# Second layer of a fused attention and MoE kernel: sums of x on VectorE, the ramp squared on ScalarE

**Profile.** One profiled execution on the slowest core, in us unless ns is written; L12 is line 12 of the kernel. 1 busy time (PEld: TensorE's weight loads), 2 busy tenths in 40 slices (PEclk: granted clock), 3 DMA queues, 4 the chain that ended last, 5 costly groups with the idle time before them and its releaser, 6 DMA issues.

```text
span 1700.8 us, 22876 instructions
## 1 busy us (share of the span) xinstructions
PE 1676.8 (99%) x8438; PEld 1431.2 (84%) x8438; DVE 984.0 (58%) x1588; ACT 565.0 (33%) x1039; POOL 290.4 (17%) x393
## 2 busy tenths in 40 slices
PE   8999999999999999999999999999999999999999
PEld 6788888888888888888888898889889889889888
DVE  6666455464454544644354777656656656656664
ACT  3433222222222222222234444334334334334332
POOL 4513012011020020200024663200200200200000
PEclk9999999999999999999999999999999999999999
DMA  6432112021121121210214534544544544544541
GB/s 177 119 78 84 27 52 55 7 65 41 38 62 38 24 52 38 64 32 13 87 44 133 209 142 136 181 118 123 178 120 119 187 119 122 180 118 120 153 118 63
DMA packets 166767, 163.02 MB, mean 96 GB/s; under 512 B 86080, under 2 KB 102464, under 8 KB 166656
## 3 DMA queue, kind: packets, MB, share of 16 engines
q1 hardware_dynamic: 161136, 143.46, 30.1%
q0 software_dynamic: 5520, 18.09, 2.8%
HBM read 127.93 MB, written 33.55 MB: 95 GB/s over the span
## 4 chain that ended last, share of the span: by engine, by line
PE 93%; DVE 3%; issue 1%; DMA 1%; ACT 1%; SPq 0%; POOL 0%; DVEq 0%; ACTq 0%
PE y_banks L722 8%; PE y_banks L724 8%; PE y_banks L723 8%; PE h_ps L703 8%; PE h_ps L704 8%; PE h_ps L708 7%; PE h_ps L756 7%; PE h_ps L759 7%; PE h_ps L757 7%; PE y_banks L784 5%; PE y_banks L782 5%; PE y_banks L786 5%; PE a_banks L786 2%; PE a_banks L784 2%; PE a_banks L782 2%; PE a_banks L649 2%
## 5 line engine op out<-in xcount | busy, mean ns | idle before, releaser
L930 DVE TENSOR_TENSOR act_buf<-h_ps,act_buf 128x512 f32<-128x512 f32 x144 | 99.5, 691 | 353.9 <-ACT act_buf L1138 353.9
L1138 ACT ACTIVATE act_buf<-h_ps 128x512 f32<-128x512 f32 x144 | 86.1, 598 | 462.2 <-PE h_ps L708 459.4
L756 PE MATMUL h_ps<-c_hi,w_ring 128*128 128x384 f32 x672 | 227.0, 338 | 11.1 <-DVE h L986 5.7
L703 PE MATMUL h_ps<-x_hi,wi_hi 128*128 128x512 f32 x576 | 228.4, 397 | 1.8 <-DVE act_buf L930 1.8
L722 PE MATMUL y_banks<-g_hi,wo_hi 128*128 128x512 f32 x576 | 229.4, 398 | 0.3 <-DVE g_lo L935 0.3
L757 PE MATMUL h_ps<-c_hi,w_ring 128*128 128x384 f32 x672 | 226.7, 337 | 0.0
L724 PE MATMUL y_banks<-g_hi,wo_lo 128*128 128x512 f32 x576 | 224.8, 390 | 0.0
L704 PE MATMUL h_ps<-x_hi,wi_lo 128*128 128x512 f32 x576 | 224.8, 390 | 0.0
L723 PE MATMUL y_banks<-g_lo,wo_hi 128*128 128x512 f32 x576 | 224.7, 390 | 0.0
L997 DVE SCALAR_TENSOR_TENSOR r<-r 128x384 f32<-128x384 f32 x192 | 116.3, 606 | 122.3 <-ACT r L1203 122.0
L759 PE MATMUL h_ps<-c_lo,w_ring 128*128 128x384 f32 x672 | 172.2, 337 | 0.0
(11 more groups left out here) (153 smaller groups left out, 2694.1 us busy)
## 6 DMA issues: line engine op xcount, KB each, us to landing
w_ring<-w_sums SPq DMA_DIRECT2D x280, 256.0 KB, 2.6
w_sums<-w_ring SPq DMA_DIRECT2D x56, 256.0 KB, 2.0
x_raw<-x_scratch SPq DMA_DIRECT2D x6, 1536.0 KB, 8.3
ring<-in_moe_w_out SPq DMA_DIRECT2D x32, 256.0 KB
x_scratch<-y_buf POOLq DMA_DIRECT2D x32, 256.0 KB, 2.8
ring<-in_v SPq DMA_DIRECT2D x56, 144.0 KB
ring<-in_q SPq DMA_DIRECT2D x496, 16.0 KB
ring<-in_k SPq DMA_DIRECT2D x52, 144.0 KB
```

The source lines that it names most:

```text
L703: e.matmul(bank, wi_hi[:, f, c, :], x_hi[:, n % 2, c, :], start=c == 0, stop=False)
L756: e.matmul(bank, w[:, 0, c, :], c_hi[:, r, c, :], start=opens and c == 0, stop=False, skip_group_check=True)
```

**Starting point.**

| what | value |
|---|---|
| median of 3 runs | 1704.8 us (1699.56 to 1705.98) |
| the profiled execution | 1702.59 us, span 1700.8 us |
| busy share of the span | TensorE 99%, VectorE 58%, ScalarE 33%, GpSimd 17% |
| TensorE's waits from 900 us to the end, all by others' results | 11.0 us in 13 waits: 8.5 us on h22 and h12 (L986, L991), 2.2 us on u2 (L973), 0.3 us on GpSimd |
| busy in the first block, 910 to 1040 us | TensorE 126.35, VectorE 94.71, ScalarE 60.42, GpSimd 80.64 of 130 us |
| busy in the second block, 1040 to 1170 us | TensorE 128.04, VectorE 84.58, ScalarE 47.15, GpSimd 11.09 of 130 us |
| h21 of a block's first group (L981), two blocks in turn | starts at 1188.46 and 1317.05 us |
| granted clock of TensorE | 0.998 |

**Task.**

```python
x = attention(q, pooled k, pooled v)          # 4608 tokens x 512
h = x @ w_in;  g = h - tanh(h);  x = g @ w_out            # first layer, d_ff = 2048
h = x @ w_in2                                             # second layer
g = where(h >= 1, h, where(h <= -1, 0, (h + 1)**2 / 4))
out = g @ w_out2
```

**Patch.** GpSimd's four sums per block move to VectorE for blocks 2 to 6: three into the groups 4, 5 and 6 of the block before, the fourth into its last group. g takes one VectorE operation on each tile of h, where it took two, and ScalarE squares its own ramp. The runs of y's matmuls go from 4, 3, 7, 4, 9, 9 to 4, 4, 7, 4, 10, 7. In a block's first group the rest of x's sum 6 is taken before h21's g, and the copy of y comes behind h22.

```diff
@@ tensor: the runs of y's matmuls
                 product(g, 1)
                 add_y2(g - 1, 0, 4)
                 product(g, 2)
-                add_y2(g - 1, 4, 7)
+                add_y2(g - 1, 4, 8)
                 product(g, 3)
-                add_y2(g - 1, 7, 14)
+                add_y2(g - 1, 8, 15)
                 product(g, 4)
-                add_y2(g - 1, 14, 18)
+                add_y2(g - 1, 15, 19)
                 product(g, 5)
-                add_y2(g - 1, 18, 27)
+                add_y2(g - 1, 19, 29)
                 product(g, 6)
-                add_y2(g - 1, 27, 36)
+                add_y2(g - 1, 29, 36)
@@ vector: form_t, as it was on GpSimd
+            def form_t(sblk, n):
+                b11, b12, b21, b22 = x_raw[:, 0:2, 0, :], x_raw[:, 0:2, 1, :], x_raw[:, 2:4, 0, :], x_raw[:, 2:4, 1, :]
+                t1 = sum_of(sblk, 5)
+                if n == 1:
+                    e.wait_ge(x_raw_in, 16 * (sblk + 1))
...
+                    e.tensor_tensor(t1, b12, b11, ALU.subtract).then_inc(s_t1, 1)
+                elif n == 2:
+                    e.wait_ge(s_t1, sblk + 1)
+                    e.tensor_tensor(t_mid[:, :, :], b22, t1, ALU.subtract).then_inc(s_t2, 1)
+                elif n == 3:
+                    e.tensor_tensor(b12, b22, b12, ALU.subtract).then_inc(s_t3, 1)
+                else:
+                    e.wait_ge(*rest_done(sblk, 1))
+                    e.tensor_tensor(t_mid[:, :, :], b21, t_mid[:, :, :], ALU.subtract).then_inc(s_t4, 1)
@@ vector: activate
-                e.wait_ge(s_r, n)
-                e.scalar_tensor_tensor(r2[:, k, :], r2[:, k, :], 1.0, r2[:, k, :], ALU.min, ALU.mult).then_inc(s_rr, 1)
                 e.wait_ge(s_rr, n)
-                e.tensor_tensor(r2[:, k, :], h, r2[:, k, :], ALU.max).then_inc(s_act, 1)
+                e.scalar_tensor_tensor(r2[:, k, :], h, 1.0, r2[:, k, :], ALU.max, ALU.min).then_inc(s_act, 1)
@@ vector: the loop over groups
+                if 4 <= j < GP - 1 and sblk + 1 < SB2:
+                    form_t(sblk + 1, j - 3)
                 if ends:
                     x_sum(sblk + 1, 0)
...
                 if ends:
                     x_sum(sblk + 1, 1)
+                    form_t(sblk + 1, 4)
                 if j == 0 and sblk:
                     x_sum(sblk, 5)
                 form_h21(g)
-                activate(g, 1)
                 if j == 0 and sblk:
                     x_sum(sblk, 6)
+                activate(g, 1)
+                form_h22(g)
+                if j == 0 and sblk:
                     store_y2(sblk - 1, 0)
-                form_h22(g)
@@ scalar: ramp
                 e.activation(r2[:, k, :], h, ACT.Relu, bias=half[:, 0:1], scale=0.5).then_inc(s_r, 1)
+                e.wait_ge(s_r, n)
+                e.activation(r2[:, k, :], r2[:, k, :], ACT.Square).then_inc(s_rr, 1)
@@ gpsimd: form_t stays for the first block alone
-                if j == GP - 2 and sblk + 1 < SB2:
-                    form_t(sblk + 1, 1)
-                    form_t(sblk + 1, 2)
-                    form_t(sblk + 1, 3)
-                if j == GP - 1 and sblk + 1 < SB2:
-                    form_t(sblk + 1, 4)
```

More of the change, by code:

```diff
@@ L968, in x_sum @@
                                 ALU.subtract).then_inc(s_c_lo["vector"], 1)
+            def form_t(sblk, n):
[3 more added lines that the diff above has]
+                    e.wait_ge(x_raw_in, 16 * (sblk + 1))
+                    if sblk == 1:
+                        e.wait_ge(s_wo_lo, 2 * FC)
+                    e.tensor_tensor(t1, b12, b11, ALU.subtract).then_inc(s_t1, 1)
[7 more added lines that the diff above has]
+                    e.tensor_tensor(t_mid[:, :, :], b21, t_mid[:, :, :], ALU.subtract).then_inc(s_t4, 1)
             def form_u2(g):
@@ L1327, in x_sum, with form_t @@
                 if r == 1:
[L1328 to L1331, removed]
+                    form_t(1)
+                    form_t(2)
+                elif r == 3:
+                    form_t(3)
                 elif r == 4:
-                    form_t(sblk, 4)
-                if r < 3 or sblk:
+                    form_t(4)
+                if r < 3:
                     return
-                e.wait_ge(s_c_hi, R7 * sblk + r + 1)
+                e.wait_ge(s_c_hi, r + 1)
                 e.tensor_tensor(c_lo[:, r, :, :], sum_of(sblk, r), c_hi[:, r, :, :].bitcast(f32),
                                 ALU.subtract).then_inc(s_c_lo["gpsimd"], 1)
-            def form_t(sblk, n):
+            def form_t(n):
                 b11, b12, b21, b22 = x_raw[:, 0:2, 0, :], x_raw[:, 0:2, 1, :], x_raw[:, 2:4, 0, :], x_raw[:, 2:4, 1, :]
-                t1 = sum_of(sblk, 5)
+                t1 = sum_of(0, 5)
                 if n == 1:
[L1344 to L1348, removed]
+                    e.wait_ge(x_raw_in, 16)
+                    e.wait_ge(s_c_lo["vector"], 1)
                     e.tensor_tensor(t1, b12, b11, ALU.subtract).then_inc(s_t1, 1)
                 elif n == 2:
-                    e.wait_ge(s_t1, sblk + 1)
+                    e.wait_ge(s_t1, 1)
                     e.tensor_tensor(t_mid[:, :, :], b22, t1, ALU.subtract).then_inc(s_t2, 1)
@@ L1355, in form_t @@
                 else:
-                    e.wait_ge(*rest_done(sblk, 1))
+                    e.wait_ge(*rest_done(0, 1))
                     e.tensor_tensor(t_mid[:, :, :], b21, t_mid[:, :, :], ALU.subtract).then_inc(s_t4, 1)
```

**After the run.** Faster: a run takes 1.0% less time than it did.

| | before | after |
|---|---|---|
| median | 1701.93 us (6 runs, 1699.56 to 1705.98) | 1683.4 us (6 runs, 1683.24 to 1684.34) |
| ratio | | 0.9898, 95% interval 0.9884 to 0.9913 |
| the profiled execution, its span | 1702.59 us, 1700.8 us | 1683.51 us, 1681.7 us |
| TensorE's waits from 900 us on | 11.0 us in 13 waits | 1.1 us in one wait |
| second layer, h12's add of the first group to that of the last | 750.25 us | 734.11 us |

The change made the kernel 1.0% faster, by 18.5 us in the medians, and its times lie closer together.

What follows compares the result with a forecast made beforehand. The prediction took TensorE to bound the second layer. Its terms summed as 1704.8 - 12.0 - 3.4 + 4 = 1693.4 us; it predicted 1693.5 us, range 1687 to 1700, with chances of 0.73 faster, 0.22 same, 0.05 slower.

Steps and rivals of the forecast that it cites:

- 4 us for the fuller last group of each block: Block's last group: ScalarE rounds six sums, VectorE gains the fourth; h21, h22, h12 about 1 us later, 0.8 us per block.
- The 12.0 us for the stretched operations: Block starts: GpSimd's sums slow VectorE's two operations on r, product 6 waits; 2.40 us in each of five blocks goes.
- TensorE bounds the layer and a steady group can't get shorter: Second layer, inside a block: a group repeats every 15.69 us, its 78 matmuls in sequence; other engines' savings can't shorten it.
- The 0.68 us at each block start: Around a block's start: should mostly go, since h22 no longer waits for the copy of y; up to 3.4 us.
- Inside a block the square on ScalarE is even: Each group: ScalarE squares four tiles at about 0.52 us each, VectorE loses 0.56 us on the same chain.
- The way to end slower: First block: ScalarE's four squares, 2.1 us in each of eight groups, delay weights, adding 17 us; about 1706 to 1710 us.

**Why the prediction missed: direction and main mechanism right, the gain too small.**

The prediction was 1693.5 us with a range of 1687 to 1700, 11.3 us below the 1704.8 us then known for the kernel before. Measured were 1683.4 us, 18.5 us below 1701.93 us. The direction and the main mechanism held, but the time lies 3.6 us below the range. The reference, which six runs put 2.9 us lower, explains part of that; a range lower by 2.9 us would still have missed.

**Two terms of the sum failed.** The prediction gave back 4 us for the fuller last group of each block, and nothing was given back. It put the new runs of y's matmuls at nothing, and they are worth 2.4 us in the pace of the groups (2.7 us with the old runs put back). The 12.0 us for the stretched operations came as 10.0 us.

**The main cause of the measured gain is that VectorE's operations on g are no longer stretched by GpSimd's sums of x.** In the kernel before, an operation with two inputs in SBUF that takes 0.56 us alone took up to 2.23 us while GpSimd's sums ran; h22, h12 or the next group's u2 came late, and TensorE waited. With only the sums moved to VectorE the kernel took 1690.87 us in place of 1701.37 us, and the second layer from its first to its last h12 fell by 10.0 us, out of 16.1 us for the whole change. Both figures hold about 1.7 us of a lower clock: in the kernel before, TensorE's granted clock was 0.50 for 3.4 us right behind the wait of 2.2 us at the end of block 1, and in no other kernel between its first and last h12; without it the sums alone give 8.3 of 14.4 us. Put back on GpSimd in the changed kernel, the sums cost less, 3.4 us in the layer (1687.96 us in place of 1683.4): an operation beside them took 2.23 us again, but at two of the five places they fell mostly on work that had more room. The transfer of x is not what stretches the operations: in the changed kernel it is issued at 1187.2 us and lands 7.9 us later, and VectorE's operations on g from 1187 to 1204 us take 0.56 us. The Trainium skill's page "SBUF — State Buffer", section "Who interferes with whom", says that a VectorE instruction with two SBUF inputs contends with a GpSimd instruction that reads SBUF, and that one with at most one SBUF input does not. The traces agree on both: in the kernel before, 2.23 us for the ramp's operation on itself; in the changed kernel with the sums put back on GpSimd, 0.55 us for the add of h22, one of whose inputs is in PSUM, at 1322.99 us, inside a GpSimd sum of 2.06 us.

Step by step:

1. *TensorE bounds the layer and a steady group can't get shorter.* The first half held: in the changed kernel TensorE waits once in the second layer, for 1.1 us. The second half failed. The steady group went from 15.685 to 15.635 us, 2.4 us over 47 groups, with no wait to save, and it was the runs of y's matmuls that did it: with the old runs put back in the changed kernel the group is at 15.685 us again and the layer 2.7 us longer. The prediction priced the new runs at nothing.

2. *The stretched operations cost 2.40 us at each of five places, 12.0 us in all, and go.* The mechanism was right, the size a bit large. Moving the sums alone gave 10.0 us: blocks 1 to 5 became shorter by 3.5, 1.9, 2.4, 0.3 and 1.9 us. The 2.40 us were read in block 3, the most costly of four places at which GpSimd's first three sums start as x lands. These lie in the second group of blocks 2 to 5, not at a block's end, and what they cost varies with the moment. At the end of block 1 the same sums run behind those of w_in2, and about 1.7 of the 3.5 us there are the clock. In block 4, with 0.3 us, the operations were stretched too, but one tile later, where the wait for them was covered. The kernel before, timeline there:

```profile
1335.73 0.55 DVE L986 TENSOR_TENSOR h<-h_ps,u 128x384 f32<-128x384 f32 x1
...
1336.96 0.97 DVE L997 SCALAR_TENSOR_TENSOR r<-r 128x384 f32<-128x384 f32 x1 [0.68 <-ACT r L1203]
1337.59 2.05 POOL L1352 TENSOR_TENSOR t_mid<-x_raw,t_one 128x768 f32<-128x768 f32 x1
1337.97 2.09 DVE L999 TENSOR_TENSOR r<-h,r 128x384 f32<-128x384 f32 x1
```

h22 (L986) is already formed when the two operations, of h22's own g, take 0.97 and 2.09 us.

3. *The 0.68 us at each block start mostly go, 3.4 us.* They went, and were larger: the last and the first group of a block together were 0.98 us too long at each of the four later starts, and are 0.1 us too long now. Moving the copy of y behind h22 and the rest of x's sum 6 ahead of g does much of it: with the old order in the changed kernel h22 starts 1.5 us later behind h21, blocks 2 to 5 are 0.4 us longer each and the layer 2.2 us. That the copy alone does it, as the prediction said, was not tried.

4. *Given back, 0.8 us a block, 4 us in all, by the fuller last group.* This is the term that failed most: nothing was given back. Against the product that each follows, h21 and h22 do start later in the last group, but by 0.8 and 0.7 us, not 1 us: in the changed kernel h22 is done at 1166.63 us and product 6 loads its first weights at 1166.91 us, where the kernel before had 1175.68 and 1176.39 us, a slack of 0.7 us. A delay smaller than the slack costs nothing, and the new run of 10 ahead of product 6 added 0.23 us of slack, one matmul of y. From product 1 to product 1 the last group of a block takes 15.63 us, like any other. The prediction set a delay of about 1 us against "slack of about the same size" and then booked 0.8 us of it as lost, where the two nearly cancel.

5. *Inside a block the square on ScalarE is even.* It is: 525 ns against the 0.52 us that was estimated, and with two VectorE operations put back blocks 2 to 5 take the same 125.06 us. But the prediction counted the square as worth nothing anywhere. Alone, with GpSimd's sums where they were, it made the layer 6.6 us shorter (4.9 us without the clock's 1.7). The likely reason is that only one operation between h and g can be stretched and not two. It and the move of the sums cure the same ill, so their gains don't add: 10.0 and 6.6 us alone, 16.1 us for the whole change including 2.7 us from the runs and 2.2 us from the order, each measured by undoing it.

6. *The way to end slower, ScalarE's squares holding up the weights in the first block.* It did not come: in the changed kernel the first block's groups 3 to 7 took 15.63 us each, and the one wait of TensorE there is not for ScalarE or GpSimd.

With the terms as measured on the second layer, the sum would have been 10.0 us for the sums, 3.4 us for the pairs at the four later block starts (4 x 0.86), 2.4 us for the pace of the groups and nothing given back: 15.8 us, against 16.1 us seen. Another 2.0 us of the 19.1 us between the profiled executions lie ahead of the second layer, in unchanged code, and all of them in the first 76 us of the execution: behind that, each add of the first layer starts about 1.96 us later in the kernel before. There TensorE in the kernel before waited 1.2 and 0.6 us for transfers of inputs and had a granted clock of 0.50 for 3.4 us (from about 19.2 us), and the changed kernel had neither. This differs by chance from one execution to the next: kernels that differ only in the second layer began it between 918.2 and 920.8 us in their profiles. The medians of all four kernels with one part undone exceed the changed kernel's by 1.2 to 1.6 us more than their second layers do. The clock is a part of this as well: the changed kernel's six runs list 0.999 to 1.000 and fifteen runs of the kernel before 0.996 to 1.000, 0.998 on average, and 0.001 of 1700 us is 1.7 us. By these averages some 2.5 of the 18.5 us between the medians go with the clock, an estimate. How much of that follows from the waits which the change removed stays open.

**What to carry to other kernels.**

When one engine's short operations show a few durations several times the usual, look at what GpSimd was doing in just those microseconds, and at whether the operations have two inputs in SBUF. Either move GpSimd's work away or leave fewer such operations on the way to the bound engine; doing both pays less than the sum. Set a delay against the slack and count only what exceeds it, and read lost time from the distance between like instructions, since the waits view showed 1.0 us where the layer was 2.2 us longer. Look at the granted clock of each stretch before a difference is put down to waits.

**What the runs showed of the hardware that had not been expected.**

- The same six matmuls took 1.13 us behind a run of 3 matmuls of y and 1.10 us behind a run of 4, and two adjoining products 2.17 us behind 9 and 2.14 us behind 7. Over 47 groups that is 2.4 us without any wait in the profile.
- The same subtraction of 128x768 took 0.95 us on VectorE and 1.85 to 2.17 us on GpSimd, so that the move shortened the work as well.
- Right behind a wait of 2.2 us TensorE's granted clock was 0.50 for 3.4 us (1039.8 to 1043.2 us of the kernel before), which cost about 1.7 us; behind another wait of 2.2 us in the same trace (1208.9 to 1211.0 us) it stayed at 1.00.
- Work on GpSimd that starts when a transfer lands meets VectorE's work at varying moments: the same three sums cost 2.4 us in one block and 0.3 us in the next. The kernel before spread over 6.4 us in six runs and the kernel with the sums alone moved over 0.7 us in four. This does not come from the sums alone, as with the old order in the changed kernel, whose sums are on VectorE too, four runs spread over 4.7 us, the slowest of them at a granted clock of 0.997.
